# Four transfers of 32 rows for each load of a piece product, and xT ahead of stT

**Profiler page.** How to read it: one execution, slowest core, us unless ns; L and a number is a source line. 1 busy time by engine, 2 the same in 40 slices (tenths; PEclk the granted TensorE clock), 3 DMA queues, 4 the chain that set the end, 5 groups by cost and what they waited for, 6 DMA issues and landing times.

```text
span 1258.1 us, 15917 instructions
## 1 busy us (share of the span) xinstructions
PE 1235.9 (98%) x5888; PEld 1005.1 (80%) x5888; DVE 661.1 (53%) x1098; ACT 468.3 (37%) x782; POOL 108.7 (9%) x167
## 2 busy tenths in 40 slices
PE   8969999999999999999999999999999999999998
PEld 5748777778778788988888888888888888888887
DVE  4637455465757664366545554446444565444333
ACT  6743434342432422244433443334333343333221
POOL 0000000024544641000000000000000000000000
PEclk9989999999999999999999999999999999999999
DMA  9864453535666532625543064440544504442043
GB/s 309 302 211 111 152 174 127 165 129 176 210 196 215 192 120 91 232 93 195 160 119 141 12 185 121 125 160 1 170 126 124 184 1 150 118 127 75 34 134 118
DMA packets 109860, 181.82 MB, mean 145 GB/s; under 512 B 12256, under 2 KB 38880, under 8 KB 107744
## 3 DMA queue, kind: packets, MB, share of 16 engines
q1 hardware_dynamic: 92192, 163.87, 40.7%
q10 hardware_dynamic: 17600, 17.04, 3.9%
HBM read 129.50 MB, written 51.38 MB: 144 GB/s over the span
## 4 chain that ended last, share of the span: by engine, by line
PE 94%; DMA 3%; DVE 1%; ACT 1%; SPq 1%; issue 0%; ACTq 0%; DVEq 0%
PE acc L1410 29%; PE acc L1299 15%; PE ab L1311 14%; PE ab L1403 14%; PE att L1403 10%; PE att L1254 2%; PE ab L1321 2%; PE ab L1500 2%; DMA raw_p<-in_w 2%; PE acc L1284 1%; PE att L1236 1%; PE att L1218 1%; PE att L1245 1%; DMA xT<-in_x_t 1%; PE att L1260 1%; PE ab L1218 0%
## 5 line engine op out<-in xcount | busy, mean ns | idle before, releaser
L1410 PE MATMUL acc<-wbig,mid 128*128 128x512 f32 x1632 | 391.5, 389 | 0.9 <-DVE mid L1112 0.9
L1410 PEld LDWEIGHTS acc<-wbig,mid 128*128 128x128 f32 x1632 | 305.2, 188 | 64.6 <-DVE mid L1112 1.9
L1299 PE MATMUL acc<-mid,wb 128*128 128x512 f32 (+1 forms) x864 | 200.4, 381 | 0.0
L1311 PE MATMUL ab<-at,sw 128*128 128x512 f32 x768 | 197.0, 400 | 0.0
L1403 PE MATMUL ab<-xc,ring 128*128 128x512 f32 x768 | 194.4, 389 | 0.9 <-ACT x2a L865 0.9
L1299 PEld LDWEIGHTS acc<-mid,wb 128*128 128x128 f32 x864 | 154.4, 188 | 30.7 <-issue 1.8
L1311 PEld LDWEIGHTS ab<-at,sw 128*128 128x128 f32 x768 | 140.4, 189 | 43.2 <-issue 15.8
L1403 PEld LDWEIGHTS ab<-xc,ring 128*128 128x128 f32 x768 | 143.9, 188 | 31.1 <-ACT x2a L865 1.3
L1403 PE MATMUL att<-xc,ring 128*128 128x512 f32 x576 | 146.1, 389 | 0.0
L1403 PEld LDWEIGHTS att<-xc,ring 128*128 128x128 f32 x576 | 108.1, 188 | 22.5
L1033 DVE TENSOR_TENSOR left<-left,ab 128x512 f32<-128x512 f32 (+1 forms) x72 | 47.4, 658 | 146.2 <-PE ab L1311 131.8
(11 more groups left out here) (118 smaller groups left out, 1216.0 us busy)
## 6 DMA issues: line engine op xcount, KB each, us to landing
ring<-combos SPq DMA_DIRECT2D x256, 256.0 KB, 2.7
combos<-comb_out SPq DMA_DIRECT2D x16, 1024.0 KB, 5.0
raw<-sw_scratch SPq DMA_DIRECT2D x58, 256.0 KB
sw_scratch<-stage_a ACTq DMA_DIRECT2D x39, 256.0 KB, 6.0
xT<-in_x_t SPq DMA_DIRECT2D x8, 1024.0 KB, 6.5
xR<-in_x SPq DMA_DIRECT2D x8, 1024.0 KB, 6.4
x_scratch<-ystage SPq DMA_DIRECT2D x8, 1024.0 KB, 8.4
out<-ystage SPq DMA_DIRECT2D x8, 1024.0 KB, 4.7
```

The source lines that it names most:

```text
L1299: last = pe.matmul(acc[:, o, 0:cols], w, r, start=m == 0 and i == 0, stop=m == MA - 1 and i == 2)
L1311: last = pe.matmul(bank, w, r, start=g == 0 and i == 0, stop=g == G - 1 and i == 2)
L1410: last = pe.matmul(acc[:, o, :], w, r, start=begin and nth == 0, stop=end and nth == 2)
```

**Starting point.**

- time, median of 3 runs: 1261.77 us (1261.11 to 1262.63)
- profiled execution: 1259.92 us, its span 1258.1 us
- TensorE matmul busy: 1235.9 us, 98% of the span
- VectorE, ScalarE busy: 661.1 us, 468.3 us
- TensorE busy, 0 to 40 us: 40.00 us
- TensorE busy, 40 to 67 us: 26.29 of 27 us
- TensorE busy, 67 to 88 us: 11.43 of 21 us
- TensorE busy, 88 to 561 us: 473.00 of 473 us
- TensorE busy, 561 to 1258 us: 691.04 of 697 us

**Reference program.**

```python
scores = scale * x @ state.T          # per head, [512, 32]
a      = softmax(scores);  xread = a @ state
a2     = softmax(scale * state @ x.T); sread = a2 @ x
x = concat([xread, sread], axis=2).transpose(0, 2, 1, 3).reshape(B * 544, 512)
x = ((x @ w1) * (x @ w2) @ w3) @ w_out           # 512 -> 1024 -> 512
h = x @ w_in                                     # 512 -> 2048
y = (h * clip(h + 3, 0, 6) / 6) @ w_out2         # 2048 -> 512
```

**Patch.** A load of a piece product, which was one transfer, is four, one for each head group, and the waits of ScalarE count four times as many landings. In `load_scores`, `xT` is issued before the four `stT` blocks.

```diff
+        PARTS = 4
+        def loads_up_to(u):
+            return sum(PARTS if FIRST[v][0] == "sw" else 1 for v in range(u % RAWP, u + 1, RAWP))
...
                 if kind == "sw":
                     if n % 2 == 0:
                         wait_pieces(n // 2 * H + H)
-                sp.dma_start(dst, unit_source(kind, n)).then_inc(raw_p_full[u % RAWP], DMA)
+                    rows = sw_source(0, n)
+                    for h in range(PARTS):
+                        sp.dma_start(dst[h * NS:(h + 1) * NS], rows[h])\
+                            .then_inc(raw_p_full[u % RAWP], DMA)
+                else:
+                    sp.dma_start(dst, unit_source(kind, n)).then_inc(raw_p_full[u % RAWP], DMA)
...
             def load_w(w):
-                load_rest(w, 0, unit_source(*REST[w]), REST[w][0])
+                sp.wait_ge(unit_lo, NP if w < RAW else NP + w - RAW + 1)
+                rows = sw_source(REST[w][1] // MA, REST[w][1] % MA)
+                for h in range(PARTS):
+                    sp.dma_start(raw[h * NS:(h + 1) * NS, w % RAW, :], rows[h])\
+                        .then_inc(raw_full[w % RAW], DMA)
 
             def load_scores(b):
+                sp.dma_start(xT[:, :, :], x_t[b].rearrange("(k h) d s -> (h d) k s", h=2))\
+                    .then_inc(scores_in, DMA)
                 for h2 in range(2):
                     for par in range(2):
 
...
                         sp.dma_start(dst[:, :, par, col:col + NS], src).then_inc(scores_in, DMA)
-                sp.dma_start(xT[:, :, :], x_t[b].rearrange("(k h) d s -> (h d) k s", h=2))\
-                    .then_inc(scores_in, DMA)
...
-                act.wait_ge(raw_p_full[u % RAWP], DMA * (u // RAWP + 1))
+                act.wait_ge(raw_p_full[u % RAWP], DMA * loads_up_to(u))
...
-                act.wait_ge(raw_full[w % RAW], DMA * (2 * t + w // RAW + 1))
+                act.wait_ge(raw_full[w % RAW], PARTS * DMA * (2 * t + w // RAW + 1))
```

More of the change, by code:

```diff
@@ L407, in wait_pieces @@
                     sp.wait_ge(stored[s], DMA * len(range(s, count, STG)))
[L409 to L415, removed]
-            def load_w(w):
-                load_rest(w, 0, unit_source(*REST[w]), REST[w][0])
+            def load_w(w):
+                sp.wait_ge(unit_lo, NP if w < RAW else NP + w - RAW + 1)
[3 more added lines that the diff above has]
+                        .then_inc(raw_full[w % RAW], DMA)
             def load_scores(b):
+                sp.dma_start(xT[:, :, :], x_t[b].rearrange("(k h) d s -> (h d) k s", h=2))\
+                    .then_inc(scores_in, DMA)
                 for h2 in range(2):
```

**After the run.** Faster: a run takes 0.58% less time than it did.

The changed kernel takes 1255.25 us (median of 7 runs, 1252.92 to 1258.54) beside 1261.85 us for the kernel before (7 runs, 1260.19 to 1262.63). The ratio is 0.9942, 95% interval 0.9931 to 0.9952: 6.6 us faster. The profiled execution of the changed kernel took 1252.92 us with a span of 1250.8 us.

What follows compares the result with a forecast made beforehand. TensorE was taken to bound the kernel nearly everywhere (98% of the span); 5 to 7 us from the wait before batch 1 plus 0 to 2.3 from the clock made 6.5 of 1261.8, so 1255.3 us, range 1252.3 to 1258.6.

Steps and rivals of the forecast that it cites:

- The mechanism: Before batch 1, a piece load occupies four of 16 DMA engines and xT's last quarter queues behind two; splitting spreads them.
- one seam: Start of batch 1, where TensorE stands idle 9.02 us until xT lands; 5 to 7 us of it gained.
- The terms of the sum: At the start of batch 1: 5 to 7 us from the shorter wait, 0 to 2.3 from the clock; sum 6.5.
- Six extra issues ahead of xT: Prologue: six more piece-load issues before xT, at 0.56 us each, cost 3.4 us, about what the stT issues gave up.
- The two piece loads ahead of xT: Prologue loads issued at 68.92 us: their 0.5 MB take four engines about 5.2 us at 101 GB/s.
- The term near its lower end: First score matmuls of batch 1, slowed by the clock at 0.50: a shorter gap gives back 0 to 2.3 us.
- The way to the other side: Before batch 1: split transfers don't spread, stT lands after late xT, wait grows 3 us, 1265 us; chance of slower 0.04.

**Why the prediction was right.**

It forecast 1255.3 us, within 1252.3 to 1258.6, and the median is 1255.25 us, 6.6 us less than before. The mechanism held; that the two agree to 0.05 us is luck: a landing earlier than stated, an earlier arrival that was not forecast and a small gain from the clock made up the sum, as told below.

**The main cause.** A load of a piece product, issued as one transfer whose outermost dimension is the four head groups, keeps only four of the 16 DMA engines busy: when such loads alone are under way, the DMA share is 0.26 and 101 GB/s are moved. The trace shows the four directly. Each transfer raises a counter (semaphore), and the updates that come from the DMA side are recorded: xT gives 16, such a load five. For the first of them that is issued in batch 1, from 87.62 to 88.17 us, the five come at 88.58 and then at 92.67, 92.87, 92.99 and 93.11 us: one long before the rest, and four that end together.

The 1 MB load of xT for batch 1 uses all 16 engines and queues behind two of those loads on four of them. These two were in at 78.21 and 82.96 us. Of the 80 updates of xT and the four stT blocks, for which TensorE waits, 76 had come by 84.63 us; the last four came at 86.57 to 87.69 us. So xT took 13.24 us, and TensorE stood idle for 9.02 us.

Cut into four transfers of 32 rows, the loads give 16 updates for each transfer, the DMA share stays near full (1.07 at 78 to 80 us), all 80 updates lie between 77.56 and 80.71 us, and TensorE waits 3.18 us. With four transfers of the same 64 KB, cut by columns so that each keeps the four head groups outermost, a transfer gave five updates again, the wait was 9.20 us and the kernel took 1265.19 us, against 1262.70 before. With two transfers of two head groups each, a transfer gave three updates, the share fell to 0.13 at 50 GB/s and the kernel took 1309.27 us. So it is the engines reached that count, not the number of transfers.

The Trainium skill, page "DMA: Bandwidth & Descriptors", section "Why a DMA increments its semaphore by 16 and not by 1", states this as a rule: for a DMA issued from SyncE or ScalarE the number of engines is the largest one up to 16 that divides the slowest dimension of both sides, and they are the lowest-numbered ones. By that rule the load of before gets four engines, the one of two head groups two and the one of 32 rows sixteen. The trace agrees: the updates number five, three and sixteen, the shares of 0.26 and 0.13 are about 4 and 2 of 16, and four loads issued together stay at 0.26, as they would if all had the same engines. The split loads reach a share of only 0.52 (137 GB/s); at 3.94 us for eight issues of 64 KB the issuing engine brings about 133 GB/s, so this says nothing against sixteen.

**Where the change acts.** The prediction placed the whole effect at one seam, the start of batch 1, since TensorE has no gap from 88 to 561 us. Right in the main: from the first score matmul of batch 1 to the end the trace takes 1170.3 us before and 1170.0 after, and splitting only the two loads directly ahead of xT, of 64, with xT issued first, made the kernel 5.3 us faster (1257.37 against 1262.70 us).

**Which part pays.** It gave the gain to the split. Right in the main: the split alone brought 4.3 us (1258.36 against 1262.64 us), issuing xT ahead of stT alone 0.8 us, with an interval that includes none (0.9981 to 1.0003). But the two don't add up. On top of the split the order does pay: the ratio goes from 0.9967 (0.9956 to 0.9977) to 0.9942 (0.9931 to 0.9952), about 3 us. While four engines are clogged, an earlier xT still ends when those four do; in that run a 16 KB block of stT took 10.07 us to land. Once all engines share the work, an earlier issue is an earlier landing.

**The terms of the sum.** Six extra issues ahead of xT were priced at 3.4 us; they cost 2.8 (3.94 us for eight where two took 1.12). xT was to leave at 73 to 74 us (the prediction's own figures, 74.45 + 3.4 - 3.7, give 74.15) and left at 72.39: besides the cheaper issues, the first of them went out 0.52 us earlier, and a pause of 0.68 us ahead of the stT issues was gone. The last of the five transfers was to land at 81 to 83 us and landed at 80.71, just outside. The wait was to be 2.2 to 4.2 us and is 3.18, 5.84 us less; it lies inside only because TensorE came 1.15 us earlier as well, for against its arrival of before, 78.81 us, it would have been 2.0. The two piece loads ahead of xT were priced at 5.2 us on their four engines. From the landing of the load ahead of them (72.48 us) to their own (82.96 us) it was 10.5 us, with other transfers under way (share 0.89 to 1.06 from 76 to 82 us); the forecast of the landing did not use this price.

**The term near its lower end, and one not forecast.** From 0 to 2.3 us were to come back from TensorE's clock. Only 0.25 us did: from the first score matmul of batch 1 to the first matmul of its next unit the trace takes 7.95 us before (87.83 to 95.78) and 7.70 after (80.84 to 88.54). The shorter wait did not spare the clock its fall: the granted clock is 0.84 at 80 to 82 us, 0.50 (1.2 GHz) at 82 to 84 and 0.80 at 84 to 86. In its place stood something not forecast: in the traces TensorE reaches the seam 1.15 us earlier. Of this, 0.52 us are there before the first piece load is issued (45.04 against 45.56 us). Of the change only the order of batch 0's five transfers has acted by then, and batch 0's first score matmul starts at 19.12 against 19.13 us; so this part looks like chance. Of the rest, 0.55 us is a wait of TensorE in the kernel before, over at 74.90 us, that the changed kernel does not have: TensorE wants a part of w3 that ScalarE splits right after a piece load, and ScalarE had waited 0.79 us for that load, issued at 63.50 us and landed at 72.48. Such a wait for w3, of 0.55 to 3.23 us in the last stretch ahead of the seam, stands in every trace but the two with all piece loads in four transfers of 32 rows. That points to the split prologue loads, on single executions. 5.84 + 1.15 + 0.25 = 7.24 of the 7.3 us between the two spans.

**The way to the other side.** The prediction's worst case was that the split transfers don't spread, with a wait that grows by 3 us and 1265 us. That very case was built with the cut by columns: 1265.19 us against 1262.70 before, though its wait grew by only 0.18 us, to 9.20; in its trace TensorE also lost 2.42 us ahead of the seam, waiting for a weight whose split stands in ScalarE's order behind that of a piece load, the last part of which took 7.86 us to land.

**What to carry to other kernels.**

Look for windows in which the DMA share sits at a fixed fraction (0.26, 0.13) while transfers are pending: here it told how many engines the transfers reach, and a rearranged source with a small outermost dimension is the first suspect. The harm of such a transfer was here less its own latency than what queued behind it on the same engines, so cut the ones directly ahead of a transfer that the busiest engine waits for; here two of 64 brought most of the gain. Reordering the issues paid here only after that (0.8 us, not clear of none, without the split; about 3 us with it).

**What the runs showed of the hardware that was not expected.**

- Issuing itself gets slower behind such loads. Four stT issues took 3.23 us in the changed kernel and 6.75 us with xT first and the piece loads whole; four loads of 64 rows took 9.16 us to issue where each reached two engines. A transfer on few engines so delays what SyncE has to issue next.
- Issuing 64 KB costs SyncE nearly as much as issuing 256 KB: 0.49 us (3.94 / 8) against 0.56 us (1.12 / 2).
- A wait of 3.18 us lowered the clock as one of 9.02 us did, and TensorE had already been at work again when it fell: in the changed kernel the wait ends at 80.84 us, and the mean of 80 to 82 us is still 0.84 (0.71 or less, had it fallen by then). How long the low clock lasts differs between executions. With only the last two loads split it is still 0.50 at 88 to 90 us, after a restart at 83.88 us, and the stretch from the first score matmul to the first transposes takes 8.19 us there (83.88 to 92.07) against 6.82 us in the changed kernel (80.84 to 87.66).
